# Scale maxima closed inside the next search, one-hot rows in three instructions, buffers cleared earlier

### Which function is being tuned?

```python
def _attn_ref(q, k, v):
    scores = scale * np.matmul(q, k.transpose(0, 1, 3, 2))
    kth = np.partition(scores, -top_k, axis=-1)[..., -top_k:-top_k + 1]   # top_k = 32
    scores = np.where(scores >= kth, scores, -1000000000.0)
    attn = np.exp(scores - np.max(scores, axis=-1, keepdims=True))
    attn = attn / (np.sum(attn, axis=-1, keepdims=True) + 1e-09)
    return np.matmul(attn, v)

def _moe_ref(x, w_in, w_out, alpha):                 # d_model 512, d_ff 2048
    h = x @ w_in
    g = np.maximum(h, 0.0) + alpha * np.minimum(h, 0.0)
    return g @ w_out

def _moe2_ref(x, w_skip, w_gate, w1, w2):            # 8 experts, 512 -> 1024 -> 512
    do_compute = x @ w_skip > 0
    out = x.copy()
    xc = x[do_compute]
    logits = xc @ w_gate
    e_idx = np.argmax(logits, axis=1)
    probs = np.exp(logits - logits.max(-1, keepdims=True))
    probs /= probs.sum(-1, keepdims=True) + 1e-09
    gate_w = probs[np.arange(len(xc)), e_idx]
    for e in range(E):
        mask = e_idx == e
        h = np.maximum(xc[mask] @ w1[e], 0.0)
        y[mask] = gate_w[mask, None] * (h @ w2[e])
    out[do_compute] = xc + y
    return out
```

### What was edited?

`search` gets a parameter `midway`, called behind its second round: `close_weights` now runs inside the second search (before: after the first), and `close_v` inside the third (before: after the second). The one-hot rows `in_row`, 24 instructions on an fp16 copy of the counting row with one column of positions each, become three instructions over eight tiles each, on fp32 operands spread by broadcast; the fp16 copy and its semaphore go. GpSimd's clearing of `xg` waits for the last attention pass (`pv_done`) and no longer for the routing's `hot_ready`.

```diff
--- before.py
+++ after.py
@@ -237,8 +237,6 @@
         g_part16 = work[0:NT, scan_at + 4 * NTILES:scan_at + 6 * NTILES].bitcast(fp16).rearrange("p (k n) -> p k n", n=NTILES)
         g_shift = work[0:NT, o:o + NTILES * E].rearrange("p (n e) -> p n e", e=E)
         o += NTILES * E
-        count16 = work[0:NT, o:o + P // 2].bitcast(fp16)
-        o += P // 2
         assert o <= WORK
         slot_gate = sb("slot_gate", [P, SLOTB])
 
@@ -306,7 +304,6 @@
         xgT_stored = sem("xgT_stored")
         gate_shifted = sem("gate_shifted")
         gate_exp = sem("gate_exp")
-        count_ready = sem("count_ready")
         gates_placed = sem("gates_placed")
         gates_summed = sem("gates_summed")
         hid_ready = sem("hid_ready")
@@ -1036,7 +1033,7 @@
         @block.vector
         def _(dve):
             dve.sem_inc(y_stored, 1)
-            def search(p, par, g, steps):
+            def search(p, par, g, steps, midway=None):
                 gp = (GROUPS * par + g) % 2
                 tiles = [scores[:, GROUP * g + j, :] for j in range(GROUP)]
                 first = isinstance(p, int) and p == 0 and g == 0
@@ -1065,6 +1062,8 @@
                             hold(dve, dve_step, steps.base + steps.used - GROUP + 1)
                         nc.vector.match_replace(left[:, j, :], best[:, gp, j, r, :], src, MASKED).then_inc(dve_step, 1)
                         steps.used += 1
+                    if r == 1 and midway:
+                        midway()
                 for j in range(GROUP):
                     hold(dve, dve_step, steps.base + steps.used - GROUP + 1)
                     hold(dve, exp_ready, TILES * p + GROUP * g + j + 1)
@@ -1140,16 +1139,13 @@
                 steps = Items(i * (2 * GROUPS * SEARCH_STEPS), 0)
                 for par in range(2):
                     for g in range(GROUPS):
-                        search(2 * i + par, par, g, steps)
                         slot = GROUPS * (2 * i + par) + g
+                        search(2 * i + par, par, g, steps, {W_SLOT + 1: close_weights, V_SLOT + 1: close_v}.get(slot))
                         if slot == W_SLOT:
                             for n in range(1, DT):
                                 fold(n)
-                            close_weights()
                         if slot == W_SLOT + 1:
                             scale_weights()
-                        if slot == V_SLOT:
-                            close_v()
                         if slot == V_SLOT + 1:
                             scale_v()
             with dve.Fori(MLP_LAG, STEPS) as i:
@@ -1174,7 +1170,6 @@
 
 
             dve.wait_ge(consts_ready, 1)
-            nc.vector.tensor_copy(count16[:, :], count_up[:, :]).then_inc(count_ready, 1)
             dve.wait_ge(acc_stored, ALL_STORED - NJ)
             lg = logits[:, :, 0:E]
 
@@ -1222,11 +1217,10 @@
 
             link(nc.vector.tensor_tensor(in_block[:, :, 1, :], columns(SLOTB, 1), across(r_pos_f[:, 1, :], SLOTB), ALU.is_equal))
             link(nc.vector.tensor_tensor(in_block[:, :, 0, :], in_block[:, :, 1, :], across(token_no[:, :], SLOTB), ALU.mult))
-            dve.wait_ge(count_ready, 1)
-            for n in range(NTILES):
-                last = nc.vector.tensor_scalar(in_row[:, n, :], count16[:, :], r_pos_f[:, 0, n:n + 1], None, ALU.is_equal)
-                if (n + 1) % ROW_TILES_AT_ONCE == 0:
-                    last.then_inc(slot_ready, 1)
+            for n in range(0, NTILES, ROW_TILES_AT_ONCE):
+                some = slice(n, n + ROW_TILES_AT_ONCE)
+                nc.vector.tensor_tensor(in_row[:, some, :], columns(P)[:, some, :], across(r_pos_f[:, 0, :], P)[:, some, :], ALU.is_equal)\
+                    .then_inc(slot_ready, 1)
 
             dve.wait_ge(gate_exp, 1)
             link(nc.vector.reduce_sum(g_part[:, 0, :], g_shift[:, :, :], axis=AX.X))
@@ -1385,7 +1379,7 @@
             low_x(PASSES_A - 1)
 
 
-            pool.wait_ge(hot_ready, 1)
+            pool.wait_ge(pv_done, PASSES_A)
             pool.memset(xg[:, :, :], 0.0).then_inc(xg_zeroed, 1)
             pool.wait_ge(xg_zeroed, 1)
             pool.wait_ge(x2_written, 16 * (1 + 2 * NTILES))
```

### What does the profiler show before the change?

How to read it: one execution, slowest core, us unless ns; L and a number is a source line. 1 busy time by engine, 2 the same in 40 slices (tenths; PEclk the granted TensorE clock), 3 DMA queues, 4 the chain that set the end, 5 groups by cost and what they waited for, 6 DMA issues and landing times.

```text
span 1118.4 us, 22555 instructions
## 1 busy us (share of the span) xinstructions
PE 924.3 (83%) x6271; PEld 616.4 (55%) x6272; DVE 907.7 (81%) x2006; ACT 631.6 (56%) x1324; POOL 427.6 (38%) x598
## 2 busy tenths in 40 slices
PE   5345588898899889988988898889888898399996
PEld 2223356575667566665756576657565666243342
DVE  4899999999999999999999999999999451711110
ACT  3785869637954784588458746964784371110100
POOL 0136647612841483068127702851384000201110
PEclk9986679999999999999999999999999799699999
DMA  7910201004001300220031003100300156735750
GB/s 205 369 34 3 51 22 33 23 2 119 8 21 50 78 0 21 75 53 10 11 96 32 21 1 101 26 22 16 81 1 1 43 191 224 237 100 180 226 197 18
DMA packets 98658, 84.05 MB, mean 75 GB/s; under 512 B 69116, under 2 KB 77308, under 8 KB 98048
## 3 DMA queue, kind: packets, MB, share of 16 engines
q1 hardware_dynamic: 94544, 78.56, 23.3%
q0 software_dynamic: 1488, 3.15, 0.8%
q10 hardware_dynamic: 2528, 1.18, 0.4%
HBM read 72.64 MB, written 11.53 MB: 75 GB/s over the span
## 4 chain that ended last, share of the span: by engine, by line
PE 55%; issue 10%; POOL 10%; ACT 9%; DMA 7%; DVE 5%; SPq 1%; POOLq 1%; ACTq 0%; DVEq 0%
PE acc L607 16%; PE acc L574 8%; PE sc L545 7%; PE acc L593 6%; DMA arena<-in_moe_w_dram 5%; PE pt_full L563 5%; POOL pos_part L361 4%; POOL arena L363 2%; PE sc L715 2%; PE pt_full L775 2%; POOL arena L1330 2%; PE acc L616 2%; ACT arena L847 2%; DVE best L1053 1%; PE acc L622 1%
## 5 line engine op out<-in xcount | busy, mean ns | idle before, releaser
L1053 DVE MAX8 best<-arena 128x8 f32<-128x576 f32 x576 | 403.5, 741 | 9.6 <-issue 5.4
L1066 DVE MATCH_REPLACE8 arena<-best,arena 128x576 f32<-128x576 f32 x432 | 315.8, 738 | 0.0
L1330 POOL TENSOR_SCALAR arena<-arena,row_inv 128x576 f32<-128x576 f32 x144 | 105.5, 750 | 360.0 <-DVE row_inv L1083 360.0
L593 PE MATMUL acc<-arena 128*128 (+1 forms) x1536 | 202.4, 286 | 28.0 <-ACT neg_part L886 26.1
L607 PE MATMUL acc<-arena 128*128 128x288 f16 x1536 | 202.0, 288 | 2.9 <-issue 2.9
L593 PEld LDWEIGHTS acc<-arena 128*128 128x128 f16 x1536 | 146.3, 98 | 78.9 <-issue 39.1
L607 PEld LDWEIGHTS acc<-arena 128*128 128x128 f16 x1536 | 149.5, 99 | 49.5 <-issue 12.9
L563 PE MATMUL pt_full<-ident,arena 128*128 128x128 f32 x576 | 101.9, 305 | 63.8 <-ACT arena L860 31.0
L838 ACT ACTIVATE arena<-sc 128x576 f32<-128x576 f32 x144 | 92.1, 642 | 86.1 <-PE sc L545 69.6
L1071 DVE SCALAR_TENSOR_TENSOR arena<-arena,best 128x576 f32<-128x576 f32 x144 | 128.0, 935 | 3.5 <-ACT arena L847 3.5
L563 PEld LDWEIGHTS pt_full<-ident,arena 128*128 128x128 f32 x576 | 72.7, 154 | 94.0 <-issue 51.0
(11 more groups left out here) (173 smaller groups left out, 942.1 us busy)
## 6 DMA issues: line engine op xcount, KB each, us to landing
arena<-in_moe_w_dram SPq DMA_DIRECT2D x64, 512.0 KB
nat<-in_v_dram SPq DMA_DIRECT2D x64, 128.0 KB, 2.2
nat<-in_k_dram SPq DMA_DIRECT2D x60, 128.0 KB, 2.7
x_rows<-x2n SPq DMA_DIRECT2D x24, 192.0 KB, 2.5
out_dram<-x2n SPq DMA_DIRECT2D x24, 192.0 KB, 2.6
nat<-in_q_dram SPq DMA_DIRECT2D x64, 64.0 KB, 2.1
arena<-in_moe_w_in_dram SPq DMA_DIRECT2D x4, 1024.0 KB, 7.3
arena<-in_moe_w_out_dram SPq DMA_DIRECT2D x4, 1024.0 KB, 13.7
```

The lines of the kernel that those rows point to most:

```text
L593: last = nc.tensor.matmul(dst[:, 0:HALF], win16[:, a, d, f * P:(f + 1) * P], xT16[:, bass.ds(row + d, 1), b, :].rearrange("p b s -> p (b s)"),
L1053: nc.vector.max(best[:, gp, j, r, :], src).then_inc(max_found if r == 0 else dve_step, 1)
L1066: nc.vector.match_replace(left[:, j, :], best[:, gp, j, r, :], src, MASKED).then_inc(dve_step, 1)
L1330: nc.gpsimd.tensor_scalar(probs[:, gp, j, :], probs[:, gp, j, :], row_inv[:, gp, j:j + 1], 1.0, ALU.mult, ALU.mult)\
```

### How fast was the old version?

| what | value |
|---|---|
| median of 3 runs | 1122.45 us (1120.51 to 1123.36) |
| profiled execution | 1120.2 us, its span 1118.4 us |
| mean granted TensorE clock | 0.943 |
| TensorE matmul busy | 924.3 us (83%) |
| VectorE busy | 907.7 us (81%) |
| ScalarE busy | 631.6 us (56%) |
| GpSimd busy | 427.6 us (38%) |

### What happened to the run time?

The kernel needs nearly the same time, 0.44% less.

| | before | changed |
|---|---|---|
| median, first series (11 runs each) | 1123.66 us (1120.51 to 1129.19) | 1118.18 us (1115.37 to 1123.20) |
| ratio, first series | | 0.9956, 95% interval 0.9935 to 0.9977 |
| median, second series, taken later (23 and 12 runs) | 1123.59 us | 1122.34 us |
| ratio, second series | | 0.9986, 95% interval 0.9972 to 1.0000 |
| profiled execution: time, span | 1120.2 us, 1118.4 us | 1123.2 us, 1121.4 us |

The kernel became a little faster: 4.9 us of 1123.66 in the first series, 1.6 us in the second. Weighted by the inverse squares of their intervals, the two ratios give 0.9977, 2.6 us; but they lie 0.0030 apart, a little more than their intervals allow (0.0025), so the size of the gain stays between the 1.6 and the 4.9 us of the two. Executions of one kernel differ by up to 11 us.

The account below looks back on a forecast made before the run. VectorE was taken to bound the kernel where the change first acts. Terms: stall 3.9, mask 1.1 and one-hot instructions 0.5, sum 5.5 us, so 1122.45 becomes 1117.0 us; likely range 1113.5 to 1120.8.

Parts of the forecast that it names:

- a removed stall: Between first and second search: VectorE's 4.23 us wait for ScalarE's sums goes, less 0.3 us; 3.9 us reach the end.
- a shorter routing: In the routing chain, each VectorE instruction is on the path: mask 1.1 us less, one-hot instructions 0.5 us less.
- the rival that the later reduction of v's maxima would delay GpSimd by some 7 us: GpSimd's later weight splitting delays ScalarE's score copies and exponentials; about 1126 us; slower by over 0.3% had chance 0.04.
- The step that let the other engines shift with VectorE: To the end of the searches VectorE waits for little else, so other engines shift with it and 3.9 us arrive.
- 0.3 was assumed: End of the second search, near 58.0 us: shared maxima return just in time, so 0.3 us is taken off.
- VectorE's waits before the change: From the second search's end to the end of the searches, VectorE was said to wait for little else.
- no stall to lose: At the close of v's maxima, the other moved reduction: it had no stall, so moving it gains nothing.
- the one-hot instructions were put at 1.17 us each: In the routing: three of 1024 columns take 3.5 us together where 24 took 3.99 us, 0.5 us less.
- That the mask was slow because of the clearing: In the routing: the 8-column mask took 1.27 us inside the x buffers' clearing, neighbours 0.16; clearing earlier saves 1.1 us.

### Why was the prediction right in its direction, and which of its steps were wrong?

The forecast was 1117.0 us, 5.5 us less, from 3.9 us for a removed stall and 1.6 us for a shorter routing. The first series gave 1118.18 us and a ratio of 0.9956 (4.9 us), a second one 0.9986 (1.6 us). The direction was right. The agreement of the size with the first series is partly chance: the second gave less than a third of the forecast, its median of 1122.34 us lies outside the stated range of 1113.5 to 1120.8 us, the two together (0.9977) lie within the 0.3% that were given a chance of 0.16, and one of the two terms did not arrive at all.

**The main cause is the removed stall.** VectorE used to wait 4.23 us between the first two searches for ScalarE's sums. With the two reductions moved into the middle of the following searches, and nothing else changed, the kernel's ratio was 0.9961 (0.9946 to 0.9976), and ScalarE began the exponentials of the second pass's last search 3.49 us earlier than before. In three profiles with the whole change this was 3.26, 2.73 and 2.22 us, in three without the moved reductions 0, 0.61 and -0.06 us. The means, 2.93 with the reductions moved and 0.18 without, differ by 2.7 us, between the 1.6 and the 4.9 us of the two series. The same seven profiles at the first routing instruction, 800 us later, differ by 2.8 us in the mean (2.27 us ahead with the reductions moved, 0.58 us behind without), though single executions lose up to 2.9 us on the way. With the shorter routing and the early clearing alone the ratio was 1.0005 (0.9986 to 1.0023). This also answers the rival that the later reduction of v's maxima would delay GpSimd by some 7 us and make the kernel slower, about 1126 us: GpSimd did begin that step at 68.00 us and not at 67.31, 0.7 us later, but its splitting of the weights waited for ScalarE and not for it. The 7 us stood without a row, and with both gains of the forecast taken off they give 1124.0 us and not 1126.

**The stall is worth what the next engine can follow.** The step that let the other engines shift with VectorE held in part. The 4.23 us went, and the wait for the scales took 0.24 us of it (0.3 was assumed; 0.26, 0.84 and 1.15 in three other profiles). VectorE came to the masking of the second pass's last search 5.6 us earlier, as some of its instructions beside GpSimd's work were also shorter. There it waited 3.37 us for ScalarE's exponentials, 1.06 us before. What passed on was 3.3 us in this profile, 2.7 and 2.2 us in two others, not 3.9. With the two moved reductions alone it was 3.5 us. ScalarE had a chain of its own through the weights: in the kernel before it was busy for 32 of the 39 us from 45 to 84, and only then waited 3.18 us for VectorE. Since the change it no longer waits there. That its chain is the limit now was shown by giving it less to do: with half of its scaling left out, VectorE's wait of 3.4 us was gone and the exponentials began 2.6 us earlier still. VectorE's waits before the change, 10 us in the 770 us that follow, were read rightly as few; they told how long it had waited, not how long it would once it ran ahead.

**The second reduction had no stall before, and got one when it stayed.** The prediction said that the reduction that closes the maxima of v had no stall to lose. That was so in the kernel before, because VectorE came late. With the reduction of the weights moved and that of v left in its old place, VectorE came to it at 60.1 us, ScalarE's sums of v were ready at 62.7 us, and it waited 2.65 us; in that profile 0.33 us of the head start were left. The times of that kernel say otherwise: its ratio was 0.9961 (0.9937 to 0.9985, 7 runs), the same as with both reductions moved. So the stall is shown, and its cost at the end is not. The count of stalls in the old order does not say which appear in the new one.

**The routing's term did not arrive.** Its instructions came out as forecast, one of them by luck: the one-hot instructions were put at 1.17 us each from one of 648 columns that took 0.83 us, but 0.83 us scaled to 1024 columns is 1.31 us, 3.9 us for three and hardly a gain over 3.99; measured were 1.16 us each. The mask took 0.17 us and not 1.27 once GpSimd no longer cleared a buffer beside it, the one-hot rows 3.49 us (3.5 forecast) and not 3.99, and the slot numbers came 13.0 us after the logits and not 14.5. But the forecast took 1.6 us in the instructions for 1.6 us at the end. What failed is this step, from the slot numbers to the end. What follows is a gather by DMA, which lands while expert 3's weights are being loaded. With the routing's changes (six profiles) it took 5.4 to 5.9 us to TensorE's first transpose, without them (two) 4.0 and 4.3 us, and that transpose came 20.3 to 20.8 us after the logits either way. With the weights held until the gather had landed, it took 3.5 us with the changes and without, and the transpose came 1.50 us earlier with them (one execution of each kernel). So contention with the weights' transfers took the 1.5 us back. The Trainium skill, "DMA: Bandwidth & Descriptors", section on queues, rings and completion order, says that each DMA engine goes round the queues that have work, packet by packet; these runs agree as far as they go, since the gather (software queue) took 4.0 to 5.9 us where the weights (hardware queue) were in flight and 3.5 us where they were not.

That the mask was slow because of the clearing was read from its neighbours' durations, and the runs agree: 1.27 us in all three profiles with the clearing beside it, where it ended 0.02 to 0.03 us behind the clearing, and 0.17 us in the seven others. The Trainium skill, "GPSIMD Engine Reference", section on key points, says that GpSimd shares its SBUF interfaces with VectorE; the early clearing, from 896.50 to 898.31 us, lies where VectorE is idle until 899.82 us.

**What stays open.** The experts took 149.2 and 148.8 us in the two profiles of the changed kernel and 142.6 us in that of before, with waits for weights of 7.1, 7.2 and 4.0 us. Kernels with the same code there took 147.1 us (reduction of v put back), 143.5 us (routing's changes alone) and 142.9 us (fewer maxima at the start), and the kernel with only the reductions moved 143.6 us. The change may make the long form likelier, or it may be the scatter of up to 11 us that executions of one kernel show; ten profiles do not settle it. Open are also why the two series differ by more than their intervals, and why the kernel with the reduction of v put back was as fast as the one with both moved.

### What carries over to other kernels?

A stall of a busy engine is worth its length only as far as the engine that feeds it can follow: read that engine's own slack (here ScalarE's one wait of 3.18 us), and look at each later wait point of the faster engine as it will be reached, not as it was. Time gained ahead of a transfer need not be time gained behind it: see what else is in flight where the transfer will now fall, and put the sum's mark at the first work that uses its data. Where executions differ by more than the effect, compare marks in the traces, and take them before the next stretch that can lose clock.

### What did the runs show of the hardware?

- A gather of 128 rows of 2 KB took 3.5 us from its issue to its first use with no weights in flight, and 4.0 to 5.9 us beside weight transfers of 512 KB.
- A VectorE instruction on 96 x 8 elements took 1.27 us beside a GpSimd memset of 1.81 us, ending 0.02 to 0.03 us behind it, and 0.17 us otherwise.
- In four of ten profiled executions 2.9 us were lost between two copies of q, in a stretch with a lower granted clock: 0.58 and 0.91, 0.72 and 0.77, 0.56 and 1.00, and 0.75 and 0.73 in two stretches of 10 us each, where the kernel before had 0.83 in one and 1.00 in the other. VectorE stood idle for 2.2 to 2.7 us in one stretch, and of the loss at most 0.4 us were won back up to the sixteenth copy. In three of ten, 40 matmuls at a granted clock of 0.54 to 0.69 took 6.9 to 7.1 us and not 5.52 us, 1.4 to 1.6 us more.
